# Windowed attention in tiles of 64 queries by 96 keys, two heads on the partitions, one step per pair

## What was changed

A tile is now 64 queries by 96 keys, nine tiles per sequence instead of six. The two heads of a pair stand on partitions 0 to 63 and 64 to 127, so that a step is a whole pair: 16 steps instead of 64 units. The scores of a step fill 864 columns over two PSUM banks. VectorE now sums the rows in an operation of its own, where ScalarE's exponential accumulated them. Queries and keys are loaded three steps ahead, the values in a transfer apart. The last two pairs are turned and weighed inside the first gate chain, and the second part of the squares' means moves into the first value chain.

```diff
-QT = 96
+QT = 64
 KW = QT + WINDOW
-UNITS = B * UNITS_B
-RING, TURNED = 8, 4
-INVERT_LAG, TURN_LAG, WEIGH_LAG, WRITE_LAG = 2, 5, 6, 8
+STEPS = B * PAIRS
+THIRDS, THIRD = 3, TILES // 3
+RING, TURNED = 3, 4
...
-            def scores(b, kk):
...
-                nc.tensor.matmul(ps[0:QT, bank, 0:HALF * KW], ident_b[:], mask[:, kind, cols],
+            def scores(t, half):
+
+                b, c = t // PAIRS, t % PAIRS
+                first, last = ((0, FIRST_BANK), (FIRST_BANK, TILES))[half]
+                if half == 0:
+                    if t >= 2:
+                        pe.wait_ge(exp_ready, t - 1)
...
+                nc.tensor.matmul(at[:, first * KW:last * KW], spread_b[:], mask[:, c // (PAIRS // 2), first * KW:last * KW],
                                  start=True, stop=False)
...
+                for i in range(first, last):
+                    for j in range(2):
+                        done = nc.tensor.matmul(at[head_rows(j), i * KW:(i + 1) * KW],
+                                                q_pad[:, c, j, i * QT:(i + 1) * QT],
+                                                k_t[:, c, key_start(i):key_start(i) + KW],
+                                                start=False, stop=(i == last - 1))
...
-            for b in range(B):
-                batch_steps(b, BODY if b else FIRST)
-            batch_steps(B, DRAIN)
+            for t in range(STEPS):
+                if t >= 3:
+                    turn(t - 3, 0)
+                    turn(t - 3, 1)
+                scores(t, 0)
+                if t >= 3:
+                    turn(t - 3, 2)
+                    weigh(t - 3, 0)
+                    weigh(t - 3, 1)
+                scores(t, 1)
+                if t >= 3:
+                    weigh(t - 3, 2)
+            mean_squares(0)
+            turn(STEPS - 3, 0)
+            turn(STEPS - 3, 1)
+            spread(0)
+            spread(1)
+            turn(STEPS - 3, 2)
+            for part in range(THIRDS):
+                weigh(STEPS - 3, part)
+            for part in range(THIRDS):
+                turn(STEPS - 2, part)
...
             for k in range(UNITS1):
                 gate1(k)
                 if k == 0:
-                    mean_squares(1)
...
+                    for part in range(THIRDS):
+                        weigh(STEPS - 2, part)
+                    for part in range(THIRDS):
+                        turn(STEPS - 1, part)
+                    for part in range(THIRDS):
+                        weigh(STEPS - 1, part)
...
-            def exps(b, kk):
...
-                                                scale=DH ** -0.5, bias=neg_max[:, kk % RING, t:t + 1],
-                                                accum_out=denom[:, kk % RING, t:t + 1])
+            def exps(t, first, last):
...
+                    done = nc.scalar.activation(expo[:, ring_at(t), i * KW:(i + 1) * KW], at[:, i * KW:(i + 1) * KW], ACT.Exp,
+                                                scale=DH ** -0.5, bias=neg_max[:, ring_at(t), i:i + 1])
...
-            def guard_sums(b, kk):
...
+            def sum_rows(t):
+
+                d = denom[:, ring_at(t), :]
+                dve.wait_ge(exp_ready, t + 1)
+                nc.vector.tensor_reduce(d, expo[:, ring_at(t), :].rearrange("p (t n) -> p t n", n=KW), AX.X, ALU.add
+                                        ).then_inc(summed, 1)
+                dve.wait_ge(summed, t + 1)
                 nc.vector.tensor_scalar(d, d, 1e-9, None, ALU.add).then_inc(denom_ready, 1)
...
+            for t in range(STEPS + 1):
+                if t >= 1:
+                    maxima(t - 1)
+                if t >= 4:
+                    write_x(t - 4)
+                if t >= 2:
+                    sum_rows(t - 2)
+                if t >= 5:
+                    add_squares_of(t - 5)
```

More of the change, by code:

```diff
@@ L18 @@
 WINDOW, DILATION = 32, 4
-SCORE_BANKS = (0, 1, 6, 7)
-SPREAD_BANKS = (1, 6, 1, 1, 1, 1)
+SPREAD_BANKS = (1, 0, 1, 1, 1, 1)
 PAIRS = H // 2
-QT = 96
+QT = 64
 KW = QT + WINDOW
 TILES = S // QT
-HALF = TILES // 2
 CLASS = S // DILATION
-UNITS_B = 2 * 2 * PAIRS
-UNITS = B * UNITS_B
-RING, TURNED = 8, 4
-SQUARE_LAG, ADD_LAG = 9, 13
-INVERT_LAG, TURN_LAG, WEIGH_LAG, WRITE_LAG = 2, 5, 6, 8
-FIRST, BODY, DRAIN = 0, 1, 2
+STEPS = B * PAIRS
+THIRDS, THIRD = 3, TILES // 3
+FIRST_BANK = 5
+SCORE_AT = 512 - FIRST_BANK * KW
+TURNED_BANKS = (4, 5)
+WEIGHED_BANK, WEIGHED_AT = 6, 512 - FIRST_BANK * QT
+RING, TURNED = 3, 4
+GATE_SUMS, VAL_SUMS = (4, 5), (6, 7)
+GATE_UPPER, GATE_LOWER = {5: (0,), 6: (1, 2)}, {7: (0, 1), 8: (2,)}
+VAL_UPPER, VAL_LOWER = {7: (0,), 8: (1, 2)}, {9: (0, 1), 10: (2,)}
+OUT_UPPER, OUT_LOWER = 10, 11
 MASKED = -1.0e9 * DH ** 0.5
@@ L237, in build, with ring_at, scores_of, weighed @@
         stored = sem("stored")
[L239 to L245, removed]
+        def ring_at(t):
+            return (t + 2) % RING
+        def scores_of(t):
+            return ps[:, :, :].rearrange("p k n -> p (k n)")[:, t % 2 * 1024 + SCORE_AT:t % 2 * 1024 + SCORE_AT + TILES * KW]
+        def weighed(rows, i, n=1):
+            start = WEIGHED_BANK * 512 + WEIGHED_AT + i * QT
+            return ps[rows, :, :].rearrange("p k n -> p (k n)")[:, start:start + n * QT]
         def head_rows(j):
@@ L375, in store_last @@
                 sp.dma_start(out_form(2, i, out[n * P:(n + 1) * P, :]), out_tile(2, i)).then_inc(stored, 16)
-            load_pair(0, 0)
-            load_pair(0, 1)
+            load_qk(0)
+            load_qk(1)
+            load_v(0)
+            load_v(1)
             sp.dma_start(g_col[:], rms_g.rearrange("(c p) -> p c", p=P),
@@ L383, in _ @@
             for c in range(2, PAIRS):
-                load_pair(0, c)
+                load_qk(c)
+                load_v(c)
+            for t in range(PAIRS, PAIRS + 3):
+                load_qk(t)
             load_gate(0)
@@ L387, in _ @@
             load_out(0)
[L388 to L392, removed]
+            for t in range(PAIRS, STEPS):
+                if t + 3 < STEPS:
+                    load_qk(t + 3)
+                load_v(t)
             for k in range(1, UNITS1):
@@ L436, in stepped @@
                     pool.wait_ge(pool_step, steps)
-            stepped(nc.gpsimd.memset(ident_b[:], 0.0), wait=False)
+            stepped(nc.gpsimd.memset(spread_b[:], 0.0), wait=False)
             for kind in range(2):
                 stepped(nc.gpsimd.memset(mask[:, kind, :], 0.0))
-                first, rest = mask[:, kind, 0:KW], mask[:, kind, KW:].rearrange("p (t n) -> p t n", n=KW)
+                half = mask[0:QT, kind, :]
+                first, rest = half[:, 0:KW], half[:, KW:].rearrange("p (t n) -> p t n", n=KW)
                 for sign in (1, -1):
@@ L468, in _, with normalise @@
                                     pattern=[[-1, P]], channel_multiplier=1).then_inc(masks_ready, 1)
[L470 to L475, removed]
+            def normalise(t):
+                pool.wait_ge(inv_ready, t + 1)
+                for part in range(THIRDS):
+                    first = part * THIRD
+                    e3 = expo[:, ring_at(t), first * KW:(first + THIRD) * KW].rearrange("p (t n) -> p t n", t=THIRD)
+                    inv = inv_den[:, ring_at(t), first:first + THIRD].unsqueeze(2).to_broadcast([P, THIRD, KW])
+                    nc.gpsimd.tensor_tensor(e3, e3, inv, ALU.mult).then_inc(normed, 1)
             def await_output(b, c):
-                pool.wait_ge(x_written, 2 * PAIRS * b + 2 * (c + 1))
-                if c > 1 or c and not (isinstance(b, int) and b == 0):
+                pool.wait_ge(x_written, PAIRS * b + c + 1)
+                if c > 1 or c and b:
                     pool.wait_ge(squares_ready, (PAIRS - 1) * b + c - 1)
@@ L523, in sum_val, with squares_of @@
                     sum_w(val_raw, val_sum, val_step, val_sum_ready, k, part)
[L525 to L538, removed]
-            for b in range(B):
-                batch_steps(b, BODY if b else FIRST)
-            batch_steps(B, DRAIN)
+            def squares_of(t):
+                await_output(t // PAIRS, t % PAIRS)
+                squares(t // PAIRS, t % PAIRS)
+            for t in range(STEPS + 1):
+                if t >= 5:
+                    squares_of(t - 5)
+                if t in GATE_SUMS:
+                    n = 2 * GATE_SUMS.index(t)
+                    sum_gate(0, (n, n + 1))
+                if t in VAL_SUMS:
+                    n = 2 * VAL_SUMS.index(t)
+                    sum_val(0, (n, n + 1))
+                if t >= 2:
+                    normalise(t - 2)
             def sum_w1(m):
@@ L589, in _ @@
             pool.wait_ge(xn_ready, DC)
[L590 to L594, removed]
+            sum_x2(0, (0,))
+            normalise(STEPS - 1)
+            squares_of(STEPS - 4)
+            sum_x2(0, (2, 3))
+            for t in range(STEPS - 3, STEPS):
+                squares_of(t)
             nc.gpsimd.memset(route_w[:], 0.0).then_inc(pool_step, 1)
@@ L653, in _ @@
         def _(pe):
```

(209 more changed lines are left out.)

111 lines of the change are left out of this document (32 added, 79 removed).

## What the kernel has to compute

```python
scores = scale * np.matmul(q, k.transpose(0, 1, 3, 2))
mask_plain = (rel >= 0) & (rel < window)                                     # 32
mask_dil = (rel >= 0) & (rel < window * dilation) & (rel % dilation == 0)    # 128, every 4th
scores = np.where(masks, scores, -1e9)
attn = np.exp(scores - scores.max(-1)); attn /= attn.sum(-1) + 1e-9
x = np.matmul(attn, v)                     # 2304 x 512 after the heads are joined
xn = x / rms(x) * rms_g                    # _moe_ref
x = (silu(xn @ w_gate) * (xn @ w_val)) @ w_out
P = sinkhorn(exp(x @ w_gate2))             # _moe2_ref, 8 rounds
out = sum(P[:, e:e+1] * (relu(x @ w1[e]) @ w2[e]) for e in range(8))
```

## Where the time went without the edit

| | before |
|---|---|
| median of 3 runs | 2086.95 us (2086.65 to 2087.81) |
| profiled execution | 2087.67 us, span 2085.6 us |
| TensorE (PE) busy | 2047.3 us, 98% |
| VectorE (DVE) busy | 1376.3 us, 66% |
| ScalarE (ACT) busy | 830.6 us, 40% |
| GpSimd (POOL) busy | 637.3 us, 31% |

### Its profile

One profiled execution on the slowest core, in us unless ns is written; L12 is line 12 of the kernel. 1 busy time (PEld: TensorE's weight loads), 2 busy tenths in 40 slices (PEclk: granted clock), 3 DMA queues, 4 the chain that ended last, 5 costly groups with the idle time before them and its releaser, 6 DMA issues.

```text
span 2085.6 us, 31054 instructions
## 1 busy us (share of the span) xinstructions
PE 2047.3 (98%) x11094; PEld 1885.3 (90%) x11094; DVE 1376.3 (66%) x2275; ACT 830.6 (40%) x1813; POOL 637.3 (31%) x611
## 2 busy tenths in 40 slices
PE   8889999999999999999999999999999999999999
PEld 7879999999989899899899998998998899899997
DVE  8767778777748755545545555555557777777766
ACT  7855554445433223223233233332334334334342
POOL 6754534544321121121122112112123333333331
PEclk9989999999999999999999999999999999999999
DMA  7411112112101011011001101101103121121121
GB/s 202 134 41 60 63 62 71 61 63 80 51 21 41 21 41 40 21 40 40 27 34 40 37 23 40 40 20 41 41 21 121 60 81 60 60 80 60 67 74 61
DMA packets 86089, 116.86 MB, mean 56 GB/s; under 512 B 5120, under 2 KB 56832, under 8 KB 86016
## 3 DMA queue, kind: packets, MB, share of 16 engines
q1 hardware_dynamic: 86016, 115.90, 16.8%
HBM read 111.17 MB, written 4.72 MB: 56 GB/s over the span
## 4 chain that ended last, share of the span: by engine, by line
PE 90%; DVE 5%; issue 2%; ACT 2%; POOL 0%; DMA 0%; SPq 0%; DVEq 0%; POOLq 0%; ACTq 0%
PE ps L764 15%; PE ps L763 15%; PE ps L762 15%; PE ps L773 14%; PE ps L775 14%; PE ps L774 14%; ACT expo L960 1%; DVE act_lo L1436 1%; PE ps L672 1%; DVE x L1398 1%; PE ps L705 1%; DVE denom L1295 0%; DVE row_max L1282 0%; PE ps L668 0%; PE ps L728 0%
## 5 line engine op out<-in xcount | busy, mean ns | idle before, releaser
L773 PE MATMUL ps<-x,w_hi 128*128 128x384 f32 x1848 | 623.6, 337 | 13.1 <-DVE y_c L1409 5.5
L775 PE MATMUL ps<-x,w_lo 128*128 128x384 f32 x1848 | 620.9, 336 | 0.0
L774 PE MATMUL ps<-x,w_hi 128*128 128x384 f32 x1848 | 620.2, 336 | 0.0
L1538 DVE SCALAR_TENSOR_TENSOR acc<-ps,prob,acc 128x512 f32<-128x512 f32 x528 | 382.9, 747 | 170.7 <-PE ps L764 170.7
L762 PE MATMUL ps<-w_hi,h_hi 128*128 128x512 f32 x1152 | 450.7, 391 | 4.2 <-DVE acc L1538 4.2
L764 PE MATMUL ps<-w_hi,h_lo 128*128 128x512 f32 x1152 | 451.7, 392 | 0.0
L763 PE MATMUL ps<-w_lo,h_hi 128*128 128x512 f32 x1152 | 451.5, 392 | 0.0
L773 PEld LDWEIGHTS ps<-x,w_hi 128*128 128x128 f32 x1848 | 348.2, 188 | 26.2 <-issue 7.9
L1058 ACT ACTIVATE ps<-ps 128x384 f32<-128x384 f32 x132 | 62.7, 475 | 759.3 <-PE ps L775 759.3
L1409 DVE TENSOR_TENSOR y_c<-ps,y_c 128x384 f32<-128x384 f32 x132 | 73.4, 556 | 436.0 <-PE ps L775 436.0
L774 PEld LDWEIGHTS ps<-x,w_hi 128*128 128x128 f32 x1848 | 348.2, 188 | 2.4
(11 more groups left out here) (148 smaller groups left out, 2519.6 us busy)
## 6 DMA issues: line engine op xcount, KB each, us to landing
w_raw<-w SPq DMA_DIRECT2D x128, 512.0 KB, 4.0
w_raw<-w_gate SPq DMA_DIRECT2D x18, 512.0 KB, 4.7
val_raw<-w_val SPq DMA_DIRECT2D x18, 512.0 KB, 3.6
w_raw<-w_out SPq DMA_DIRECT2D x18, 512.0 KB, 3.7
v_t<-v_win SPq DMA_DIRECT2D x16, 384.0 KB, 4.5
k_t<-kT SPq DMA_DIRECT2D x16, 288.0 KB, 3.1
q_pad<-qT SPq DMA_DIRECT2D x32, 144.0 KB, 3.9
result<-acc SPq DMA_DIRECT2D x5, 768.0 KB, 4.5
```

Of the source, the lines that this page charges most:

```text
L773: nc.tensor.matmul(dst, hi, x_hi, start=(opens and c == 0), stop=False, skip_group_check=True)
L774: nc.tensor.matmul(dst, hi, x_lo, start=False, stop=False, skip_group_check=True)
L775: last = nc.tensor.matmul(dst, lo, x_hi, start=False, stop=(c == HALF_D - 1), skip_group_check=True)
L1538: nc.vector.scalar_tensor_tensor(out=o, in0=y, scalar=weight, in1=o, op0=ALU.mult, op1=ALU.add).then_inc(o_free, 1)
```

## Expected

In the attention stage no engine alone set the pace before; the new pair was taken as TensorE bound. 2087 - 16 (faster pairs) + 4 (filling) - 5 (drain) = 2070 us, range 2058 to 2083 us.

## On the chip

Faster: a run takes 0.54% less time than it did.

The changed kernel takes 2075.01 us (2074.38 to 2077.89, four runs) against 2087.38 us; the ratio is 0.9946, 95% interval 0.9933 to 0.9958. It is 12 us faster.

A forecast was written before the change was run, and what follows sets the result against it.

The forecast's parts named there:

- the main mechanism: Attention pairs: TensorE stays fullest; smaller score products cut its 3.3 us to 2.15 us, a pair from 6.3 to about 5.3 us.
- 16 pairs save about 1 us each, 16 us: Attention stage: each pair goes from 6.3 to about 5.3 us, TensorE bound, so 16 pairs save about 16 us.
- the sums' move relieves ScalarE: Attention exponentials: nine without the sum's read take about 3.2 us, instead of twelve at 0.37 us plus 0.2 us reads.
- 4 us of filling: Attention pipeline: three whole pairs of lag instead of about six quarters cost some 4 us.
- draining in the first gate chain gives 5 us: First gate chain: the last two pairs drain where TensorE is busy only 15.1 of 20 us, gaining 5 us.
- its own case for the other side: Attention and first gate chain: pairs stay at 6.3 us, filling is lost, chain starts late: 2095 us; slower 0.08.

## Afterwards

### Why the prediction was right, and where its sum was not

The prediction said 2070 us (2058 to 2083): 2087 less 16 us for faster pairs, plus 4 us for filling a coarser pipeline, less 5 us for draining the last two pairs inside the first gate chain. Measured were 2075.0 us. The direction and the main mechanism held, but none of the three terms came as it was set. The attention up to the last pair's maxima gave 19.7 us; the filling did not show; from there to the first down projection, where the drain was to give 5 us, 13.4 us were lost; and 5.6 us came from code behind it that did not change. That these add up to 12 us, within 5 us of the forecast, is in part luck.

**The main cause.** The last ten of the 16 pairs of the attention take 54.2 us instead of 72.5 us, and that is the gain. In settled pairs, those beside which no weights are split, TensorE sets the pace in both kernels (busy 27.72 of 28.81 us before, 18.65 of 19.39 us after), and a pair takes 4.85 instead of 6.07 us because TensorE needs 4.66 instead of 5.84 us for it. The forecast's reading of this was right: score products in the form that the weighing already had, 128 x 64 with the two heads on different halves of the output partitions, were set at 0.12 us and took 0.107 us, where they had taken 0.273 us. With the scores computed one head after the other, so that neighbours share a half, the same products took 0.158 us, a pair 5.66 us, and the kernel 2080.8 us (ratio 0.9974 against 0.9946): of the 1.22 us per settled pair, 0.81 us hang on the two heads alternating. The other 0.4 us no run separates: the score products are also smaller, and the mask products, which the forecast left about as they were, fell from 1.37 to 0.70 us per pair. The Trainium skill, "TensorE: Matmul & The Clock Gate", section "Part 3: Packing small matmuls — row/col tiling", says that small matmuls placed on different tiles of the array can run concurrently; the trace agrees, by a factor of 0.158/0.107 = 1.5 for two. Whether the products themselves overlap, or only the loads of their weights, no run here separates.

**The step "16 pairs save about 1 us each, 16 us" was mis-sized in both directions.** The first six pairs gained 1.4 us in all: DMA is busy 98% of those 40 us, TensorE waits 7.2 us for queries and 3.3 us for GpSimd's division of the exponentials, which stands behind weight sums that wait for the gate weights. With the first weights fetched ahead of the early queries and keys the sixth pair came no sooner (41.2 us against 40.0 us). The other ten pairs gained 18.3 us, some 1.8 us each. About 12 us of it are the 1.22 us per settled pair. The other 6 us were won around the weight splits, where a pair took 8.3 us before (43.7 us for 5.25 pairs) and 5.8 us after (34.8 us for six); the granted clock, 0.95 of full in the last ten pairs before and 1.00 after, has a part in this that was not measured by itself. Together 19.7 us, not 16.

**The step "the sums' move relieves ScalarE" was no part of the gain.** The forecast counted each read of an accumulated sum with its full 0.2 us and so saw ScalarE lose 3.6 us per pair; it lost 1.85 us (5.39 to 3.54 us), on an engine that did not set the pace. VectorE's new row sum takes 1.03 us per pair, and VectorE sets the pace of the pairs in which it also splits weights. With the sums back in ScalarE's exponentials the last ten pairs took 48.9 us instead of 54.2 us and the kernel 2070.0 us (0.9912 against 0.9946). With the sum cut to a third of its columns they took 51.4 us.

**The step "4 us of filling" was not seen as a cost.** The sixth pair came 1.4 us earlier than before. No run separates the filling there: transfers hold the first pairs of the changed kernel, while in the kernel before TensorE was busy 37.7 of the 41.3 us.

**The step "draining in the first gate chain gives 5 us" failed.** From the last pair's maxima to the first down projection the changed kernel takes 64.1 us, and with the last two pairs drained ahead of the chain 64.3 us, with 2073.0 us for the kernel, not distinguishable from 2075.0; the kernel before took 50.7 us. So the place of the drain neither gained nor lost, and the loss has other causes. Between the first gate product and the first down projection the changed kernel needs 51.6 us instead of 36.6 us. Of the 15.1 us lost, 8.0 us are one wait: the copy of the first value chain's first product, to which TensorE adds the next ones, stands on ScalarE behind the upper weights of the second gate chain, these behind GpSimd's weight sums, and these behind squares of the last two pairs, which are written only after the first gate chain. With those sums formed ahead of the squares, and nothing else changed, the wait fell to 0.6 us, the stretch to 42.5 us and the kernel to 2067.3 us (0.9908). Another 4.0 us are the turning and weighing between the two chains (123.86 to 127.89 us). The forecast looked for the price of the drain on TensorE's idle time and not on the queues of the engines that feed the next chain; its own case for the other side had named two engines held back there, but charged it to the pairs and to the start of the chain. What the granted clock, 0.77 instead of 0.86 in this stretch, has in the remaining 3 us was not tried by itself; with the wait gone it was 0.84.

**Not in the sum at all:** unchanged code behind the first down projection was 5.6 us shorter in the profiled run. The granted clock shows most of it: before it fell in three stretches of 25 us there (0.93, 0.86, 0.93), after in one of them (1.00, 0.93, 1.00). In the kernel before TensorE had been busy almost without a gap ahead of each fall (109.7 of 110.5 us, 273.5 of 275 us, 958.9 of 960 us). A mean below 1.00 mixes the levels of 2.4 and 1.2 GHz. From these means the loss is estimated at 25 x (0.07 + 0.14 + 0.07) = 7.0 us against 25 x 0.07 = 1.8 us, so 5 us between them. Kernel before, then after:

```profile
275.00:300.00 25.00, 22.25 (x121) 21.96 (x121) 18.03 (x29) 10.44 (x21) 8.03 (x9) 0.93 0.21 64
575.00:600.00 25.00, 23.38 (x149) 19.47 (x148) 11.42 (x19) 9.86 (x19) 7.42 (x7) 0.86 0.00 1
1560.00:1585.00 25.00, 22.26 (x95) 18.27 (x94) 20.25 (x28) 8.97 (x15) 7.80 (x6) 0.93 0.30 105
```

```profile
275.00:300.00 25.00, 25.00 (x147) 25.00 (x146) 17.43 (x30) 11.74 (x24) 8.62 (x9) 1.00 0.20 64
575.00:600.00 25.00, 25.00 (x139) 23.18 (x137) 9.79 (x18) 6.86 (x14) 8.29 (x10) 0.93 0.13 43
1560.00:1585.00 25.00, 21.20 (x109) 19.28 (x110) 16.94 (x23) 9.59 (x17) 11.43 (x9) 1.00 0.25 91
```

In the profiled executions of the six variants of the changed kernel the same code took 1915.2 to 1918.6 us, with two or three falls of the clock near the same places; the kernel before took 1921.1 us in its only profile. So some 3 us of this differ from one profile to another, and whether the change itself brings about the rest is open. So of the 12 us, about 6 us are shown to be won by the first down projection, out of 21 us at the first gate product.

### What to carry to other kernels

Work moved from a drain into the next stage is paid for in the queues of every engine, 8.0 us here: before moving it, list what stands behind it on GpSimd, VectorE and ScalarE, and whether the next chain waits for that. Cut both traces at the same places of the program and make the sum by stretch; a forecast can meet the total while its terms are wrong. When an operation moves between engines, look at the steps in which the receiving engine has other work, not at its mean.

### What the runs showed of the hardware

- 32-bit products of 128 x 64 by 96 columns, alternating between the halves of the output partitions, took 0.107 us each; in sequences on one half, 0.158 us each.
- ScalarE's read of an accumulated sum is recorded with 0.2 us, but mostly lies over the next exponential. With the read, exponentials of 96 columns followed each other every 0.32 us and five took 1.70 us; without it five took 1.24 to 1.26 us. The lines with the read, from the run with the sums on ScalarE (start, length, what):

```profile
79.74 0.34 ACT L994 ACTIVATE expo<-ps,neg_max 128x96 f32<-128x96 f32 x1
79.96 0.20 ACT L994 ACTIVATION_READ_ACCUMULATOR expo<-ps,neg_max 128x1 f32 x1
80.05 0.34 ACT L994 ACTIVATE expo<-ps,neg_max 128x96 f32<-128x96 f32 x1
```

So the read costs about 0.09 us per exponential, or 0.07 us by ScalarE's busy time in the last ten pairs (45.16 instead of 39.17 us, with 90 reads). That is 0.6 to 0.8 us per pair on an engine with room, where VectorE's sum in its place costs 1.03 us on one that has none in the pairs with a weight split.
